# PSUM banks by kind of stage, in place of one ring of seven, in the attention stages of a fused attention and expert kernel

**Trace summary.** How to read it: one execution, slowest core, us unless ns; L and a number is a source line. 1 busy time by engine, 2 the same in 40 slices (tenths; PEclk the granted TensorE clock), 3 DMA queues, 4 the chain that set the end, 5 groups by cost and what they waited for, 6 DMA issues and landing times.

```text
span 1416.4 us, 19457 instructions
## 1 busy us (share of the span) xinstructions
PE 1379.4 (97%) x7303; PEld 1217.4 (86%) x7303; DVE 802.1 (57%) x1515; ACT 516.6 (36%) x1152; POOL 510.6 (36%) x499
## 2 busy tenths in 40 slices
PE   5989999999999999999999999999999999999998
PEld 3667798999889989998999999889888988888887
DVE  5776456554555555555555555554555576566565
ACT  4766543233323333332233333223323355433321
POOL 3553443463323332342233234323332264432310
PEclk8999999999999999999999999999999999999999
DMA  5331011000100100010101001101110010110102
GB/s 125 96 84 31 15 46 45 31 30 30 45 30 31 42 34 31 30 46 30 31 31 45 31 30 35 41 30 31 45 31 30 16 45 16 58 33 30 31 0 90
DMA packets 72596, 55.93 MB, mean 39 GB/s; under 512 B 40240, under 2 KB 60720, under 8 KB 72496
## 3 DMA queue, kind: packets, MB, share of 16 engines
q1 hardware_dynamic: 72496, 54.62, 12.9%
HBM read 51.46 MB, written 3.15 MB: 39 GB/s over the span
## 4 chain that ended last, share of the span: by engine, by line
PE 92%; DVE 3%; issue 2%; ACT 1%; POOL 1%; DMA 0%; DVEq 0%; SPq 0%; ACTq 0%; POOLq 0%
PE bank L874 46%; PE bank L853 40%; PE bank L723 1%; PE bank L749 1%; PE bank L758 1%; PE bank L782 1%; ACT prob L1084 0%; PE bank L791 0%; DMA q_raw<-in_q 0%; DVE x_sum L1240 0%; DVE prob L1351 0%; POOL acc L1521 0%; POOL x_lo L1540 0%; DVE mask L1190 0%; DVE part L1264 0%
## 5 line engine op out<-in xcount | busy, mean ns | idle before, releaser
L1296 DVE SCALAR_TENSOR_TENSOR acc<-bank,gate,acc 128x512 f32<-128x512 f32 x336 | 251.9, 751 | 279.8 <-PE bank L874 273.1
L874 PE MATMUL bank<-dn_hi,hid_lo 128*128 128x512 f32 x960 | 379.1, 395 | 0.0
L853 PE MATMUL bank<-x_hi,up_hi 128*128 128x384 f32 x1120 | 377.4, 337 | 1.3 <-ACT part L1044 0.9
L874 PE MATMUL bank<-dn_hi,hid_hi 128*128 128x512 f32 x960 | 373.7, 389 | 4.7 <-issue 2.6
L874 PE MATMUL bank<-dn_lo,hid_hi 128*128 128x512 f32 x960 | 377.8, 394 | 0.0
L853 PE MATMUL bank<-x_lo,up_hi 128*128 128x384 f32 x1120 | 376.3, 336 | 0.0
L853 PE MATMUL bank<-x_hi,up_lo 128*128 128x384 f32 x1120 | 374.8, 335 | 0.0
L853 PEld LDWEIGHTS bank<-x_hi,up_hi 128*128 128x128 f32 x1120 | 210.4, 188 | 19.7 <-ACT part L1044 4.8
L853 PEld LDWEIGHTS bank<-x_lo,up_hi 128*128 128x128 f32 x1120 | 210.4, 188 | 14.8
L874 PEld LDWEIGHTS bank<-dn_hi,hid_lo 128*128 128x128 f32 x960 | 180.0, 187 | 38.1
L853 PEld LDWEIGHTS bank<-x_hi,up_lo 128*128 128x128 f32 x1120 | 210.3, 188 | 0.0
(11 more groups left out here) (129 smaller groups left out, 1091.3 us busy)
## 6 DMA issues: line engine op xcount, KB each, us to landing
up_raw<-in_moe_w SPq DMA_DIRECT2D x32, 512.0 KB, 3.4
dn_raw<-in_moe_w SPq DMA_DIRECT2D x32, 512.0 KB, 3.6
up_raw<-in_moe_w_in SPq DMA_DIRECT2D x8, 512.0 KB, 3.5
dn_raw<-in_moe_w_out SPq DMA_DIRECT2D x8, 512.0 KB, 3.5
q_raw<-in_q SPq DMA_DIRECT2D x12, 256.0 KB, 3.2
k_raw<-in_k SPq DMA_DIRECT2D x12, 256.0 KB, 3.1
v_t<-in_v SPq DMA_DIRECT2D x12, 256.0 KB, 3.0
out<-acc SPq DMA_DIRECT2D x12, 256.0 KB, 2.0
```

Source lines behind the costliest of these rows:

```text
L853: i = raw.matmul(dst[:, 0:N], w[:, a, c, :], moving[:, m, c, :], start=(first and c == 0 and p == 0), stop=(c == 1 and p == 2), skip_group ...
L874: ins = raw.matmul(bank[D_BANKS[d % 2]][:, :], hid[:, 2 * j + half, cut], w[:, j, :], start=(j == 0 and p == 0), stop=(j == 1 and p == 2))
L1296: raw.scalar_tensor_tensor(acc[:, T, :], src, gate[:, T, x:x + 1], acc[:, T, :], ALU.mult, ALU.add).then_inc(dve_y, 1)
```

**Starting point.**

| what | value |
|---|---|
| median time of 3 runs | 1418.73 us (1418.06 to 1420.15) |
| the profiled execution's own time | 1418.38 us |
| its span | 1416.4 us |
| TensorE matmul busy (PE) | 1379.4 us, 97% of the span |
| VectorE (DVE), ScalarE (ACT), GpSimd (POOL) busy | 57%, 36%, 36% |
| chain that ended last, by engine | PE 92%, DVE 3%, issue 2%, ACT 1%, POOL 1% |
| chain, by line | L874 46%, L853 40%, attention's L723, L749, L758, L782, L791 1% each |

**Computes.**

```python
# q, k, v: (2, 8, 768, 64); n_sink = 4, window = 128
scores = q @ k^T / sqrt(64)
scores = where(is_sink | in_window, scores, -1e9)
a = exp(scores - max); a = a / (sum(a) + 1e-9)
x = (a @ v)                      # as (1536 tokens, 512)
P = sinkhorn(exp(x @ w_gate))    # 8 rounds, (1536, 8)
x = sum_e P[:, e] * (relu(x @ w1[e]) @ w2[e])   # w1: (8, 512, 1024)
out = relu(x @ w_in) ** 2 @ w_out               # w_in: (512, 2048)
```

**Change tried.** Each stage of attention gets a bank by its kind. The four scores of a group take banks 0 to 3, the two turned probabilities banks 4 and 5, `turn_sinks` bank 4 too, and all other stages (`prep_q`, `prep_k`, `turn_r`, `logits`, `turn_logits`) bank 6. Behind the plan's mark "mixed", where the experts begin, the ring of two is as before. The order of the stages is the same; which earlier copy a stage waits for follows from the bank.

```diff
         def place_scratch():
-            ring, n, held = list(range(7)), 0, {}
+
+            ring, n, held = None, 0, {}
             for stage in plan:
                 if stage[0] == "mixed":
                     ring, n = list(SCRATCH), 0
...
                 for one in ((stage, ("turn_x2", *stage[1:])) if stage[0] == "turn_x" else (stage,)):
-                    b = ring[n % len(ring)]
-                    n += 1
+                    if ring:
+                        b = ring[n % len(ring)]
+                        n += 1
+                    elif one[0] == "scores":
+                        b = one[2] % HG
+                    elif one[0] == "turn":
+                        b = HG + one[3]
+                    else:
+                        b = HG if one[0] == "turn_sinks" else HG + 2
                     before_it[one] = release(held[b]) if b in held else None
                     held[b], scratch[one] = one, bank[b]
```

**Estimate beforehand.** In attention in-order TensorE was taken to set the pace through long stretches, with any loss paid in full; 4.2 + 5.6 - 2.9 = 6.9 us more gave about 1425.6 us, range 1421.0 to 1433.0 us.

**Effect.** The kernel now needs 1.4% more time.

The changed kernel takes 1438.67 us (median of 4 runs, 1437.92 to 1440.84), against 1418.76 us before: 19.9 us more, a ratio of 1.0141 (95% interval 1.0128 to 1.0154). It is slower, as forecast, but by almost three times the forecast 6.9 us.

A forecast was written before the change was run, and what follows sets the result against it.

The forecast's parts named there:

- That sharing bank 6 puts a hole in front of prep_k at ten tile ends, on the path: At attention's tile ends, prep_k waits ten times for ScalarE's copy to r_t, delaying the scores; 4.2 plus 5.6 us.
- Six tile ends at 0.7 make 4.2 us, four at 1.4 make 5.6 us: Added wait of prep_k for the r_t copy, sized from tile ends near 110 us (0.7 us) and 66 us (2.9 us).
- there VectorE and GpSimd are behind too, so I count half: At tile ends like that near 66 us, half of prep_k's 2.9 us delay was counted, as 1.4 us at four.
- The logits wait may only move, to turn_r: In attention, the scores' 1.0 us wait for the logits' copy, counted as removed, might instead stand before turn_r.
- The 2.9 us of removed waits: In attention, turned probabilities stop waiting for r_t, scores for logits and turned probabilities: 1.1, 1.0 and 0.8 us gained.
- The strongest way to the other side: New hole falls into TensorE's idle time for r_row or x_sum, removed waits all gained: 1415.8 us; chance of faster 0.06.

**Why the prediction had the right sign and a third of the size.**

The main cause is the wait that bank 6 puts between turn_r and prep_k: TensorE may not turn the next tile's keys until ScalarE has copied the turned reciprocals to r_t. With this wait alone added to the old ring the kernel took 1436.3 us, 17.4 us over before; the whole change cost 19.9 us. With prep_k moved out of that bank the changed kernel got 9.4 us of it back. The smaller cause is a second wait at that bank, of turn_r for VectorE's copy of the logits: 5.7 us alone on the old ring. With both waits the old ring took 1440.5 us, as long as the changed kernel within the noise.

- **That sharing bank 6 puts a hole in front of prep_k at ten tile ends, on the path: right.** TensorE's waits in the changed kernel name ScalarE's copy to r_t ten times, 10.1 us.
- **"Six tile ends at 0.7 make 4.2 us, four at 1.4 make 5.6 us": mis-sized, and the main miss.** The sum of 9.8 us stands against 17.4 us measured. The step that failed is "there VectorE and GpSimd are behind too, so I count half". Tile ends of that kind, with logits directly before turn_r, are three and not four; at 1.4 us they make 4.2 us of the sum. With the wait added to the old ring at these three alone the kernel took 8.6 us more, for holes of 2.83, 1.92 and 2.37 us. VectorE was not behind: in front of its copy to kT, which needs prep_k, it stood idle for 8.4 us at these three in place of 3.0, and over all tile ends its waits there for TensorE went from 3.8 to 16.6 us in the changed kernel. Its waits for GpSimd did not shrink (5.9 and 6.0 us). An engine that stands at the very result that is late hides nothing. The other seven make 5.6 us of the sum and cost 8.0 us (5.0 to 11.1). In the trace of the kernel with the wait at these seven, five of the holes were 0.6 to 1.0 us and the two in front of prep_k of tiles 4 and 5, where ScalarE splits weights just before its copy, 1.4 us each; one hole at 0.7 us was read and taken for six.
- **A slower clock behind the holes: a term that the prediction did not have.** In the trace of the kernel with the wait at the three tile ends, 9.0 us were lost from turn_r of the first to the turn_r behind the third: 7.1 us of holes, less 2.1 us of other waits whose place they took, and about 4 us by which matmuls behind the holes took longer than before (the last section has the clock).
- **"The logits wait may only move, to turn_r": wrong.** Alone on the old ring that wait cost 5.7 us, and the prediction had it as a gain of 1.0 us or nothing. Before, the late copy of the logits held back the scores, behind prep_k in TensorE's order; after, it holds back turn_r, which stands ahead of prep_k, so that ScalarE's copy and prep_k come after it as well. TensorE's waits for it are 11.8 us in the changed kernel, but 6.2 us of that take the place of waits for r_row (6.5 before, 0.3 after).
- **The 2.9 us of removed waits, for r_t, the logits and turned probabilities: no gain of the new banks that the runs show.** They are gone from the changed kernel's trace, but also from that of the old ring with both waits added, which took 1440.5 us against 1438.7 us, with intervals that overlap. 2.1 us of them went with the wait for r_t at the three tile ends alone: the new hole stands where they stood, and a term that the hole itself swallows is no gain beside it.
- **The strongest way to the other side, that the hole falls into idle time for r_row or x_sum: partly so, and only for the logits.** It explains why 12.3 us of waits for the logits cost 5.7 us. With the wait for r_t added at all ten tile ends, the waits for r_row stayed at 6.5 us: those holes did not fall there.

The terms put right: 17.4 us for r_t and 5.7 us for the logits, each alone; 21.6 us measured together on the old ring, against 19.9 us for the change. Of the 19.6 us between the spans, 16.3 were lost before the first expert product. The other 3.3 us are the slower clock at two places outside attention's tile ends, 1.7 us around the last pair of logits and 1.6 us near the end; both are in the last section. Both come behind waits that the kernel before has too, at the full clock, and whether the change brought them is not shown.

Two statements of the Trainium skill bear on this. "PSUM — Partial Sum Buffer", in the section "Engine vs sequencer instructions", says that the queues of ScalarE and VectorE are strictly first in, first out, and that matmuls start in program order. The trace agrees on TensorE: with the wait for r_t at three tile ends of the old ring, VectorE's copy of the logits, for which the scores had waited in the kernel before, was done at 66.38 us, and the scores still began only behind prep_k, at 69.41 us. "Perfetto Trace Analysis", in the section "Optimization Strategy", says that the same gap repeating on the engine that should be saturated can mean that there is not enough PSUM for the next tile. Here the gap came back ten times with the same banks in number as before; what differed was which stages shared one, and moving one stage took 9.4 us away.

**What to carry to other kernels.**

A buffer shared by two stages that stand next to each other in an in-order engine's list is a wait for the first one's reader, at every round; list each bank's holders in the order of the list and put the longest distance between them. Where one bank takes all that is left over, its stages wait for each other. Size such a hole at each place where it comes from the time at which the reader really finishes, and call it hidden only if the engine that should be behind is busy there and not idle for that same result. Do not count a wait that stands at the same place as a gain beside the hole.

**What the runs showed of the hardware.**

A hole in TensorE's work costs more than its length where it is followed by a slower clock. In the old ring with the wait of prep_k for r_t added at three tile ends, the windows around the hole of 2.83 us (window, its length, PE, PEld, DVE, ACT and POOL busy us, then granted clock, DMA share, GB/s) show the clock at 1.00 before it, at 0.51 behind it:

```profile
60.00:66.00 6.00, 4.34 (x36) 2.44 (x33) 5.22 (x17) 3.85 (x11) 3.20 (x4) 1.00 0.17 38
66.00:68.30 2.30, 0.00 (x0) 0.00 (x0) 0.38 (x2) 2.30 (x7) 1.45 (x2) 0.94 0.00 0
68.30:71.50 3.20, 3.11 (x12) 1.90 (x12) 1.48 (x5) 0.68 (x3) 2.46 (x3) 0.51 0.26 61
```

That is the lower level, 1.2 GHz. The four transposes of prep_k took 1.08 us there against 0.60 before, and the eight scores 2.17 us against 1.19. Behind the hole of 1.92 us the scores took 1.09 us against 0.71 and the products with v 1.82 against 1.09. Timelines, the kernel before and then this one:

```profile
65.79 0.60 PE L723 MATMUL bank<-ident,k_raw 128*128 128x128 f32 x4
67.03 1.19 PE L749 MATMUL bank<-kT,qT 64*128 64x272 f32 x8 [0.64 <-DVE logitT L1374]
...
80.49 0.71 PE L749 MATMUL bank<-kT,qT 64*128 64x128 f32 x8 [0.34 <-DVE logitT L1374]
...
82.24 1.09 PE L782 MATMUL bank<-pT,v_t 128*64 128x128 f32 x16
```

```profile
68.39 1.08 PE L723 MATMUL bank<-ident,k_raw 128*128 128x128 f32 x4 [2.83 <-issue]
69.41 2.17 PE L751 MATMUL bank<-kT,qT 64*128 64x272 f32 x8
...
84.89 1.09 PE L751 MATMUL bank<-kT,qT 64*128 64x128 f32 x8
...
86.96 1.82 PE L784 MATMUL bank<-pT,v_t 128*64 128x128 f32 x16
```

So the first hole cost another 1.5 us behind it (0.48 for the transposes and 0.98 for the scores). Behind the second and the third the same count gives 1.6 and 1.0 us.

Not every such wait is followed by a slower clock. The last pair of logits comes soon after a wait of 1.9 us in the kernel before and in the changed one, and took 1.89 us before, 3.29 us after; across it the gap between the two kernels grew from 16.3 to 18.0 us:

```profile
156.58 1.89 PE L809 MATMUL bank<-acc,wg 128*8 128x256 f32 x8
```

```profile
173.17 3.29 PE L817 MATMUL bank<-acc,wg 128*8 128x256 f32 x8
```

Near the end both kernels wait 2.04 us for the same sum. Behind it the granted clock stayed at 1.00 before and was 0.50 for three microseconds after, and this is the last 1.6 us between the spans (the matmul behind the wait and the window, before and then after):

```profile
1403.44 0.50 PE L874 MATMUL bank<-dn_hi,hid_hi 128*128 128x512 f32 x1 [2.04 <-DVE acc L1299]
1402.00:1405.00 3.00, 1.56 (x7) 1.30 (x8) 1.76 (x3) 0.19 (x1) 0.00 (x0) 1.00 0.25 94
```

```profile
1421.38 0.50 PE L882 MATMUL bank<-dn_hi,hid_hi 128*128 128x512 f32 x1 [2.04 <-DVE acc L1307]
1422.00:1425.00 3.00, 3.00 (x9) 2.32 (x8) 0.69 (x1) 0.00 (x0) 0.00 (x0) 0.50 0.47 175
```

Of the six other kernels' traces, the two with the wait at seven and at three tile ends show both falls of the clock, and the other four neither. So two of these traces can differ by some 3 us that no added wait accounts for.
